# Attention and two MLPs on one core: all values of a pair in one group, and the first MLP in tiles of 512 tokens

## The diff under test

- Attention: `values(p)` takes all units 0 to 5 of a pair at once, and stands with `values_tail(p)` in slot 1 of the next pair, behind that slot's scores and transposes. Units 0 and 1 of pT get a second place, by the parity of the pair. VectorE divides the results of the pair before in slot 2, in front of its row maximum of unit 6; ScalarE copies unit 2 in slot 2 and not in slot 1.
- First MLP: one tile of 256 tokens and four of 512 in place of six of 384.
- Weights of the second MLP: GpSimd splits w_in too, and all eight chunks (w_in and the scaled w_out2, high and low parts) go to DRAM and come back into the place of the first MLP's weights once its last hidden product is done. Before, only the four chunks of w_out2 did, and ScalarE and VectorE split w_in.
- Second MLP: each row tile's output products stand in front of the transposes of the next and not behind them; the order of the first tiles is changed, and the products of row tile 2 have banks of their own.

```diff
-NT = 384
-TILES = TOK // NT
+NT, NT0 = 512, 256
+TILES = 1 + (TOK - NT0) // NT
...
-EARLY_UNITS, LATE_UNITS = (0, 1, 2, 3), (4, 5)
-EARLY_AT = 4
+TWICE = 2
+MAIN_UNITS = tuple(range(NU - 1))
+def pt_at(u, par):
+    return PTOFF[u] + (PTW if par and u < TWICE else 0)
...
-TOB, TOC = 5, 2 * P
+TOB, TOC = 7, 0
...
# sync engine
+            load_raw(NWA + NWO)
+            for m in range(NWI + NWG):
+                if m > 0:
+                    e.wait_ge(w2_stored, 32 * m)
+                if m + 1 < NWI + NWG:
+                    load_raw(NWA + NWO + m + 1)
+                store_w2(m)
+            e.wait_ge(w2_stored, 32 * (NWI + NWG))
+            e.wait_ge(ab_mm, FT * TILES)
+            for m in range(NWI + NWG):
                 for part, w in enumerate((wb_hi, wb_lo)):
...
+                    e.dma_start(w[:, m, :].bitcast(f32), w2_dram[m, part]).then_inc(w2_loaded[m], 16)
...
# tensor engine
                 elif u == 1:
-                    since(e, x_ready, p)
+                    since(e, pT_ready[NU], p)
...
                 u = NU - 1
                 e.wait_ge(pT_ready[u], p + 1)
                 e.wait_ge(pT_ready[NU], p + 1)
+                e.wait_ge(rmain_ready, p + 1)
...
                     if before and u == 1:
                         next_scores(u)
                         transposes(p, u)
+                        values(p - 1, i - 1 + par, 1 - par)
+                        values_tail(p - 1, 1 - par)
                     else:
...
                         next_scores(u)
-                        if before and u == 0:
-                            values(p - 1, i, 1 - par, LATE_UNITS)
-                            values_tail(p - 1, 1 - par)
...
-                    if u == EARLY_AT:
-                        values(p, i, par, EARLY_UNITS)
...
             def row_tile(n):
                 h_rows(n + 1)
+                out_rows(n - 1)
                 z_turn(n)
-                out_rows(n - 1)
 
             for m in range(KT):
                 mlp1_out(TILES - 1, m)
-                if m == 1:
+                if m == 2:
                     e.wait_ge(ab_ready, FT * TILES)
-                if m == 1 or m == 2:
-                    h_rows(m - 1)
+                if m >= 2:
+                    h_rows(m - 2)
             z_turn(0)
             row_tile(1)
...
# scalar engine
                     if u == 5:
                         widen_rinv(p)
-                    if u in ACT_COPIES and u != 2:
-                        copy_pT(p, u)
-                    if u == 1:
-                        copy_pT(p, 2)
+                    if u in ACT_COPIES:
+                        copy_pT(p, par, u)
                     if u == NU - 2:
-                        copy_pT(p, NU - 1)
+                        copy_pT(p, par, NU - 1)
...
# vector engine
+                    if u == 2 and before:
+                        divide_main(p - 1)
+                        divide_tail(p - 1)
                     if u < 3:
                         row_max(p, 4 + u)
...
-                    if u == 0 and before:
-                        divide_tail(p - 1)
...
-                    if u == 1 and before:
-                        divide_main(p - 1)
```

More of the change, by code:

```diff
@@ L72, with attention_mlp @@
 ACT_COPIES = (1, 2, 4)
-TOB, TOC = 5, 2 * P
+TOB, TOC = 7, 0
 OB = 6
 RB = 7
-def attention_mlp(nc, qT, kT, v_main, v_tail, s_in, w3T, w_out1, w12, w_in, w_out2, g, w3o_dram, rel_dram, gw_dram, out):
+def attention_mlp(nc, qT, kT, v_main, v_tail, s_in, w3T, w_out1, w12, w_in, w_out2, g, w3o_dram, rel_dram, w2_dram, out):
     f32, f32r, bf16 = mybir.dt.float32, mybir.dt.float32r, mybir.dt.bfloat16
@@ L151, in attention_mlp @@
                 selq = sb(pr, "selq", [P, QW])
-            pT = sb(ph, "pT", [P, PTW])
+            pT = sb(ph, "pT", [P, PTW + PTOFF[TWICE]])
         with ExitStack() as ph:
@@ L162, in attention_mlp @@
             wo_lo = sb(ph, "wo_lo", [P, NWO, CHUNK], f32r)
[L163 to L169, removed]
+            whi = sb(ph, "whi", [P, 1, CHUNK], f32r)
             hneg = sb(ph, "hneg", [P, 1])
@@ L179, in attention_mlp @@
             osb = sb(ph, "osb", [P, DM])
+            ex = sb(ph, "ex", [P, F])
+            solu = sb(ph, "solu", [P, F])
+            z = raw[:, 0, :]
             zT_hi.append(sb(ph, "zT_hi2", [P, FT, P], f32r))
@@ L208, in attention_mlp @@
         gw_scaled, whi_ready, wlo_ready = sem("gw_scaled"), sem("whi_ready"), sem("wlo_ready")
-        gw_stored, gw_loaded = sems("gw_stored", 2), sems("gw_loaded", NWG)
-        wi_loaded, wihi_ready, wilo_ready = sems("wi_loaded", NWI), sem("wihi_ready"), sem("wilo_ready")
+        w2_stored, w2_loaded = sem("w2_stored"), sems("w2_loaded", NWI + NWG)
         xhi_ready, xlo_ready = sem("xhi_ready"), sem("xlo_ready")
@@ L219, in attention_mlp, with h_bank, tile_at, tile_width @@
         out_mm, out_copied, stored = sem("out_mm"), sem("out_copied"), sem("stored")
-        NCH = NWA + NWO + NWG
+        NCH = NWA + NWO + NWI + NWG
         x3 = xT[:, :].rearrange("p (k n) -> p k n", k=KT)
+        def h_bank(n):
+            return 6 if isinstance(n, int) and n == 2 else 0
+        def tile_at(n):
+            return 0 if isinstance(n, int) and n == 0 else n * NT - (NT - NT0)
+        def tile_width(n):
+            return NT0 if isinstance(n, int) and n == 0 else NT
         def xcols(start, n):
@@ L277, in load_raw @@
                     src = w3o_dram[:, :, m * P:(m + 1) * P]
+                elif n < NWA + NWO + NWI:
+                    m = n - NWA - NWO
+                    src = w_in[m * P:(m + 1) * P, :]
                 else:
-                    src = w_out2[n - NWA - NWO]
+                    src = w_out2[n - NWA - NWO - NWI]
                 dst = raw[:, n % RAWS, :]
@@ L358, in _, with store_w2 @@
                 load_raw(n)
[L360 to L364, removed]
-                for part, w in enumerate((wb_hi, wb_lo)):
[L366 to L379, removed]
+            def store_w2(m):
+                n = NWA + NWO + m
+                e.wait_ge(whi_ready, 2 * NWA + NWO + m + 1)
+                e.dma_start(w2_dram[m, 0], whi[:, 0, :].bitcast(f32)).then_inc(w2_stored, 16)
+                e.wait_ge(wlo_ready, n + 1)
+                e.dma_start(w2_dram[m, 1], raw[:, n % RAWS, :]).then_inc(w2_stored, 16)
+            load_raw(NWA + NWO)
[8 more added lines that the diff above has]
+            for m in range(NWI + NWG):
+                for part, w in enumerate((wb_hi, wb_lo)):
+                    e.dma_start(w[:, m, :].bitcast(f32), w2_dram[m, part]).then_inc(w2_loaded[m], 16)
             with e.Fori(0, ROWS) as n:
@@ L465, in _, with split_wo @@
             prep(0, 0, 0)
-            def split_w(n):
+            def split_wo(n):
                 e.wait_ge(raw_loaded[n % RAWS], 16 * (n // RAWS + 1))
                 r = raw[:, n % RAWS:n % RAWS + 1, :]
[L471 to L480, removed]
+                hi, lo = wo_hi[:, n - NWA:n - NWA + 1, :], wo_lo[:, n - NWA:n - NWA + 1, :]
                 e.tensor_scalar(hi, r, 1.0, 1.0, ALU.mult, ALU.mult).then_inc(whi_ready, 1)
@@ L483, in split_w, with split_w2 @@
                 e.tensor_tensor(lo, r, hi.bitcast(f32), ALU.subtract).then_inc(wlo_ready, 1)
+            def split_w2(m):
+                n = NWA + NWO + m
+                e.wait_ge(raw_loaded[n % RAWS], 16 * (n // RAWS + 1))
+                r = raw[:, n % RAWS:n % RAWS + 1, :]
+                if m >= NWI:
+                    halves = raw[:, n % RAWS, :].rearrange("p (h n) -> p h n", h=2)
+                    g = 2 * (m - NWI)
+                    gains = g_sb[:, g:g + 2, :].broadcast_to([P, 2, CHUNK // 2])
+                    e.tensor_tensor(halves, halves, gains, ALU.mult).then_inc(gw_scaled, 1)
+                    e.wait_ge(gw_scaled, m - NWI + 1)
+                since(e, w2_stored, 32 * m)
+                e.tensor_scalar(whi[:, :, :], r, 1.0, 1.0, ALU.mult, ALU.mult).then_inc(whi_ready, 1)
+                e.wait_ge(whi_ready, 2 * NWA + NWO + m + 1)
+                e.tensor_tensor(r.bitcast(f32r), r, whi[:, :, :].bitcast(f32), ALU.subtract).then_inc(wlo_ready, 1)
             def split_half(h):
@@ L513, in _ @@
             for n in range(NWA, NWA + NWO):
-                split_w(n)
+                split_wo(n)
             e.wait_ge(g_loaded, 16)
-            for n in range(NWA + NWO, NCH):
-                split_w(n)
+            for m in range(NWI + NWG):
+                split_w2(m)
             def root(n):
@@ L636, in transpose_last, with values @@
                     .then_inc(trans_done[NU], 1)
-            def values(p, i, par, units):
-                for u in units:
+            def values(p, i, par):
+                for u in MAIN_UNITS:
                     e.wait_ge(pT_ready[u], p + 1)
-                if units[0] == 0:
-                    since(e, xmain_ready, p)
-                    e.wait_ge(v_loaded[par], 32 * (i + 1))
+                since(e, xmain_ready, p)
+                e.wait_ge(v_loaded[par], 32 * (i + 1))
```

(93 more changed lines are left out.)

7 lines of the change are left out of this document (removed).

## The program it belongs to

```python
# q, k, v: (4, 8, 576, 64)   s: (4, 8, 576)
scores = scale * q @ k^T
bias   = -(cum[..., :, None] - cum[..., None, :])      # cum = cumsum(max(s, 0))
scores = where(causal, -1e9, scores + minimum(bias, 0))
attn   = exp(scores - max) / (sum + 1e-9)
x = (attn @ v) as 2304 tokens x 512
x = ((x @ w1) * (x @ w2)) @ w3 @ w_out                  # first MLP, hidden 1024
h = x @ w_in                                            # second MLP, hidden 1024
solu = h * softmax(h)
out = (layernorm(solu) * g_ln) @ w_out2
```

## The kernel as it stood

| what | before |
|---|---|
| time, median of 3 runs | 736.46 us |
| the profiled execution's own time | 735.37 us |
| its span | 733.7 us |
| TensorE (PE) busy | 728.5 us, 99% of the span |
| VectorE (DVE) busy | 349.4 us, 48% |
| ScalarE (ACT) busy | 289.9 us, 40% |
| GpSimd (POOL) busy | 219.1 us, 30% |
| granted clock of TensorE | 1.0 |
| chain that ended last | PE 99% |

### Profiler output for the unedited kernel

The page is one execution under the profiler, slowest core; times in us unless marked ns, Lnnn a source line. Parts: engine busy times, 40 slices in busy tenths (PEclk is TensorE's granted clock), DMA queues, the critical chain, the costliest instruction groups (busy, mean ns, idle before and its releaser), DMA issues.

```text
span 733.7 us, 12743 instructions
## 1 busy us (share of the span) xinstructions
PE 728.5 (99%) x4790; PEld 666.1 (91%) x4790; DVE 349.4 (48%) x782; ACT 289.9 (40%) x639; POOL 219.1 (30%) x192
## 2 busy tenths in 40 slices
PE   9999999999999999999999999999999999999998
PEld 8878888888899999999999999999988888888886
DVE  5647777777762403212212123024666566565653
ACT  5348778877872312212212122123322222222321
POOL 4847999999930990000000000000000000000000
PEclk9999999999999999999999999999999999999999
DMA  9799887787530364000000000005000000000001
GB/s 258 220 216 283 195 208 194 194 209 178 128 98 1 115 229 173 0 1 0 0 0 0 0 0 0 0 1 205 24 15 21 22 29 14 29 14 29 14 29 44
DMA packets 27787, 62.21 MB, mean 85 GB/s; under 512 B 5360, under 2 KB 13552, under 8 KB 27248
## 3 DMA queue, kind: packets, MB, share of 16 engines
q1 hardware_dynamic: 27760, 61.86, 30.0%
HBM read 45.38 MB, written 11.75 MB: 78 GB/s over the span
## 4 chain that ended last, share of the span: by engine, by line
PE 99%; ACT 0%; DVE 0%; issue 0%; POOL 0%; POOLq 0%
PE ps L698 27%; PE ps L761 14%; PE ps L816 13%; PE ps L790 13%; PE ps L623 6%; PE ps L655 5%; PE ps L548 5%; PE ps L597 3%; PE ps L598 3%; PE ps L799 2%; PE ps L668 1%; PE ps L606 1%; PE ps L605 1%; PE ps L676 1%; PE ps L532 1%; PE ps L544 0%
## 5 line engine op out<-in xcount | busy, mean ns | idle before, releaser
L522 POOL TENSOR_TENSOR st<-st,mhalf 128x1 f32<-128x1 f32 x18 | 9.9, 551 | 433.1 <-DVE st L1206 433.1
L698 PE MATMUL ps<-x_hi,wa_hi 128*128 128x384 f32 x384 | 128.7, 335 | 0.2 <-issue 0.2
L698 PE MATMUL ps<-x_hi,wa_lo 128*128 128x384 f32 x384 | 128.3, 334 | 0.0
L698 PE MATMUL ps<-x_lo,wa_hi 128*128 128x384 f32 x384 | 128.3, 334 | 0.0
L1128 DVE TENSOR_TENSOR ab<-a_sb,ps 128x384 f32<-128x384 f32 x48 | 26.6, 555 | 187.8 <-ACT a_sb L907 187.8
L874 ACT ACTIVATE prob<-prob,nmax 128x128 f32<-128x128 f32 (+2 forms) x144 | 83.0, 578 | 12.6 <-DVE nmax L1093 12.6
L907 ACT ACTIVATE a_sb<-ps 128x384 f32<-128x384 f32 x48 | 23.6, 492 | 124.9 <-PE ps L698 124.9
L698 PEld LDWEIGHTS ps<-x_hi,wa_hi 128*128 128x128 f32 x384 | 72.1, 188 | 0.5 <-issue 0.4
L698 PEld LDWEIGHTS ps<-x_lo,wa_hi 128*128 128x128 f32 x384 | 72.1, 188 | 0.0
L698 PEld LDWEIGHTS ps<-x_hi,wa_lo 128*128 128x128 f32 x384 | 72.1, 188 | 0.0
L761 PE MATMUL ps<-ab_hi,wo_lo 128*128 128x384 f32 x192 | 64.2, 334 | 0.0
(11 more groups left out here) (132 smaller groups left out, 1465.0 us busy)
## 6 DMA issues: line engine op xcount, KB each, us to landing
qraw<-qT SPq DMA_DIRECT2D x32, 288.0 KB, 4.4
kraw<-kT SPq DMA_DIRECT2D x32, 288.0 KB, 4.5
kb<-kst SPq DMA_DIRECT2D x16, 288.0 KB
out<-osb SPq DMA_DIRECT2D x18, 256.0 KB, 2.0
vv<-v_main SPq DMA_DIRECT2D x16, 256.0 KB, 4.5
raw<-w SPq DMA_DIRECT2D x8, 512.0 KB, 6.9
gw_dram<-gw_split SPq DMA_DIRECT2D x4, 1024.0 KB, 4.8
w_two<-w3T SPq DMA_DIRECT2D x5, 512.0 KB, 4.3
```

What stands on the lines that cost most here:

```text
L698: mm = e.matmul(o, x[:, f, ws], y[:, k, :], start=(k == 0 and t == 0), stop=(k == KT - 1 and t == 2))
```

## Forecast, written ahead of the run

The prediction took TensorE, busy 99% of the span, to bound the kernel. Its terms for attention, first MLP and that MLP's end summed as 736.5 + 16 - 4 + 3 = about 751 us, range 738 to 758.

## On the chip

Change in run time: +2.8%.

The changed kernel takes 757.59 us (median of 4 runs, 756.44 to 759.14), the kernel before 736.44 us (median of 4) on the same chip: a ratio of 1.0277, 95% interval 1.0247 to 1.0308. It is slower by 21 us. The profiled execution is the slowest of the four (759.14 us, span 757.4 us against 733.7 us).

The account below looks back on a forecast made before the run.

Parts of the forecast that it names:

- The attention, +16 us forecast: Pairs of the attention: TensorE arrives 1.5 us early and waits for ScalarE's copies; 11.6 us a pair, 1.1 longer, 15 periods.
- The first MLP, -3 to -4 us forecast: First MLP's products: wider tiles take 296 us instead of 299 us, with 256 columns estimated at about 0.12 us.
- The second MLP, +3 us forecast: Where the second MLP starts: output rows 0 come right behind two row products and wait for VectorE, about +3 us.
- wait for VectorE's long chain once: At the end of the first MLP, output rows 0 wait a single time for VectorE's chain, about +3 us.
- The strongest other way: ScalarE absorbs the lost cover, pairs save 0.2 us each, only wider tiles count: about 729 us; faster by over 1%: 0.14.

## Review

### Why the prediction was right, and one of its sizes wrong

The forecast was 751 us, slower, in a range of 738 to 758 us; measured were 757.6 us. The sum had three terms.

**The attention, +16 us forecast: right, and the main cause.** The step was that ScalarE needs about 5.5 us from unit 6's scores to unit 6's copy, that the 24 value products in the middle of the pair were what TensorE did meanwhile, and that a pair would go from 10.5 to 11.6 us without them. In the trace after, the same stretch of ScalarE's queue takes 5.47 us, TensorE waits 0.8 us for the copy of unit 4 and 0.3 us for the widened sums in each of 15 periods, and the periods are 11.56 us on average against 10.51 us before: +15.7 us. With the 24 products alone put back into the middle of their own pair the kernel took 739.5 us, 18.1 us less; its periods are 10.36 us, so shorter than before the change too. With the products left in one group and only ScalarE's order altered, so that the two copies and the widened sums come ahead of the exponentials of units 1 to 3, it took 743.2 us, 14.4 us less. So most of the price comes from the group's place against ScalarE's order, and not from the group itself. The 3.7 us between these two times stay open: in the second kernel TensorE still starts two steps of a pair some tenths of a us late. Of the 18.1 us, 15.4 us stand in the trace as the two waits (11.4 and 4.0 us); the rest is not taken apart by any run. Part of it is likely in how a wait is counted: from the end of the product before it, 0.33 us after the start of a score product of 384 columns, while the next product starts 0.18 us after it where nothing waits.

**The first MLP, -3 to -4 us forecast: right.** With six tiles of 384 tokens in the changed kernel it took 761.1 us, 3.5 us more. Products of 256 columns, estimated at 0.12 us, stand 0.119 us apart in the trace (13 distances in 1.55 us from 246.41 to 247.96 us). The Trainium skill, in "TensorE: Matmul & The Clock Gate", section "Back-to-back issue gap", gives columns divided by 2.4 GHz plus about 2.5 ns for a lone product, and 131 ns for 512 columns in a stream with weight loads. The trace differs from both: 0.227 us for 512 columns and 0.173 us for 384 make 0.42 ns a column and some 12 ns for each product, and the measurement decides.

**The second MLP, +3 us forecast: mis-sized, 11.3 us measured.** The step that failed was "wait for VectorE's long chain once". That wait came as forecast (3.02 us), but three things stood beside it, which the sum put at nothing. First, TensorE waited 0.57 us for the split of row tile 2's inputs. Second, after the wait of 3.02 us its granted clock fell: 0.58 in the window from 550 to 555 us, 13 products about 0.43 us apart instead of 0.227 us, 2.7 us more in the profiled execution. This part varies: in the profiles of three edited kernels with the same wait it was 1.6, 1.6 and 0 us. With 13 products that nobody reads put into the wait, the clock stayed at 1.0 there in that kernel's profile, and its time of 756.3 us is within the noise of 757.6 us. Third, the new order has a second open place at the end: the output products of row tile 15 now stand in front of the transposes of tile 16 and no longer cover the chain of the last two tiles behind them, and TensorE waited 2.37 and 1.83 us there. Together 10.5 us in that execution. With the order of the second MLP alone put back the kernel took 746.3 us, 11.3 us less, with a clock of 1.0 there. The prediction counted the first tiles of the loop and not the last ones; here VectorE's chain came to lie open at both ends.

**The strongest other way, 729 us if ScalarE absorbed the lost cover**, did not come, but its number stands for something: with the 24 products and the second MLP's order both put back, the kernel took 729.5 us, ratio 0.9897 to the kernel before (0.987 to 0.9924). The wider tiles (3.5 us) and a pair shorter by about 0.15 us (some 2 us in 15 periods) are gains; losses of 18 us and 11 us stood on top of them.

### What to carry to other kernels

- Before work of a busy engine is moved, ask which queue of another engine runs underneath it. Here ScalarE was 40% busy over the whole span, and yet 0.2 us of slack at one copy was all there was; the 1.5 us taken from over it came back as 1.05 us in every pair (11.56 against 10.51 us). Work out the loop from release to release, not from shares.
- If such a wait appears, the cheaper cure may be the order of the other queue: what TensorE needs next goes ahead of what it needs later (14.4 of 18.1 us here).
- Where a loop's order changes, look at the first and the last turns too; and a wait of TensorE of some us can cost a second time in its clock (up to 2.7 us behind a wait of 3.02 us here).

### What the runs showed that was not expected

The granted clock fell after a single wait of 3.02 us, and the next 13 products stood about 0.43 us apart, nearly twice the usual 0.227 us. The granted clock of that stretch (552 to 557 us) was 0.50, the lower of the clock's two levels, 1.2 GHz. The Trainium skill, in "TensorE: Matmul & The Clock Gate", section "Wait — 56ns, not 53.3ns?", has 426.7 ns between products of 512 columns at that level; the trace agrees (0.426 us on average from 552.32 to 557.01 us).

Not every wait of 2 to 3 us does this. With the 24 value products put back, the same wait of 3.01 us left the clock at 1.0 (window from 533 to 538 us of that kernel). In the changed kernel's trace the wait of 2.37 us that ends at 740.04 us left the clock at 1.0; in the kernel with the first wait filled, the same 2.37 us, ending at 737.40 us, were followed by 0.50. Which wait is followed by a fall can differ from one execution to the next. And a fall need not cost anything: behind the wait of 2.37 us the slower products only took up time that TensorE would otherwise have waited for VectorE (0.24 us left of 1.83 us).
